# Attention rows and router logits from one product per block, with the x multiply one step earlier

### What does this kernel compute?

```python
# attention: q, k, v are (2, 8, 768, 64); n_global = 8, n_local = 96
scores = q @ k.T / sqrt(64) + bias          # bias: -slope of the head * distance
scores = where(keep, scores, -1e9)          # first n_global keys, and the last n_local
a = exp(scores - max); a = a / (sum(a) + 1e-9)
x = (a @ v) as rows of 512 = 8 heads * 64   # 1536 tokens
# a mixture of 8 experts, one per token
logits = x @ w_gate                         # 512 x 8
e = argmax(logits);  weight = softmax(logits)[e] * sigmoid(x @ w_output_gate)[e]
x = weight * (relu(x @ w1[e]) @ w2[e])      # 512 -> 1024 -> 512
# a gated product
out = ((x @ w_a) * (x @ w_b)) @ w_out       # 512 -> 1536 -> 512
```

### Which lines change?

Each block of `oT` is multiplied once, with 160 columns side by side: a unit matrix (128 columns, which gives the turned-back rows) and the gates (32). GpSimd writes the unit columns once; the gates are loaded behind them, in pieces of 128 bytes. Results of a tile lie in two PSUM banks, four pieces 256 apart; two tiles in turn use banks 0 and 1, or 1 and 2, of a tensor of four banks; rank sits in the gaps of bank 1. VectorE's x multiply is issued in the ninth step and not the tenth. TensorE waits for x in three more places.

```diff
-        wg = at("wg", [P, PAIRS, 4 * E], F32, att + 61 * KB)
+        wg = at("wg", [P, PAIRS, P + 4 * E], F32, att + 58 * KB + 512)
...
-        score_ps = [pb[0], pb[1], half[2]]
+        score_ps = [pb[0], pb[1], half[3]]
         probT_ps = [pb[2], pb[3]]
-        o_ps = [half[0], half[1]]
-        logit_ps = half[3][:, 0:H * 2 * E]
-        rank_ps = half[3][:, 256:256 + E]
-        closed_ps = half[3][:, 256 + E:256 + 2 * E]
+        o_ps = [half[0], half[2]]
+        both_ps = [wide[:, 0:1024].rearrange("p (c n) -> p c n", c=PAIRS),
+                   wide[:, 512:1536].rearrange("p (c n) -> p c n", c=PAIRS)]
+        rank_ps = half[1][:, 192:192 + E]
+        closed_ps = half[1][:, 192 + E:192 + 2 * E]
...
-        LAG_DEN, LAG_COPY, LAG_LOGIT, LAG_CHOICE, LAG_X, LAG_REXP, LAG_RANK = 6, 7, 7, 8, 10, 9, 11
+        LAG_DEN, LAG_COPY, LAG_LOGIT, LAG_CHOICE, LAG_X, LAG_REXP, LAG_RANK = 6, 7, 7, 8, 9, 9, 11
...
-                        sp.dma_start(wg[:], wg_d).then_inc(s_gates, 16)
+                        sp.dma_start(wg[:, :, P:P + 4 * E], wg_d).then_inc(s_gates, 16)
...
+            for c in range(PAIRS):
+                G.tensor_copy(wg[:, c, 0:P], ident[:]).then_inc(s_units, 1)
...
                         pe.wait_ge(s_choice, 2 * it + t + 1)
+                        pe.wait_ge(s_x, 2 * it + t + 1)
...
                         pe.wait_ge(s_oc1, 2 * it + t + 1)
-                        for k in range(KD):
-                            nc.tensor.transpose(o_ps[t % 2][:, k * P:(k + 1) * P], oT[:, k, :], ident[:])
                         if not first or t:
+                            pe.wait_ge(s_x, 2 * it + t)
                             pe.wait_ge(s_rankc, 2 * it + t)
...
                         for c in range(PAIRS):
-                            last = nc.tensor.matmul(logit_ps[:, c * 4 * E:(c + 1) * 4 * E], oT[:, c, :],
-                                                    wg[:, c, :], start=True, stop=True)
+                            last = nc.tensor.matmul(both_ps[t % 2][:, c, 0:P + 4 * E], oT[:, c, :], wg[:, c, :],
+                                                    start=True, stop=True)
                         last.then_inc(s_lg, 1)
...
-                        nc.vector.tensor_tensor(x_cur[:, par, 0:DM].rearrange("p (h d) -> p h d", h=H),
-                                                o_ps[par].rearrange("p (h d) -> p h d", h=H),
-                                                rden[:, par, :].unsqueeze(2).broadcast_to([P, H, D]),
-                                                ALU.mult).then_inc(s_x, 1)
+                        nc.vector.tensor_tensor(x_cur[:, par, 0:DM].rearrange("p (c h d) -> p c h d", c=PAIRS, h=2),
+                                                both_ps[par][:, :, 0:P].rearrange("p c (h d) -> p c h d", h=2),
+                                                rden[:, par, :].rearrange("p (c h) -> p c h", h=2).unsqueeze(3)
+                                                .broadcast_to([P, PAIRS, 2, D]), ALU.mult).then_inc(s_x, 1)
```

More of the change, by code:

```diff
@@ L164, in build @@
         pb = [psum(f"bank{i}") for i in range(4)]
-        pw = [psum("wide0", (P, 1024)), psum("wide1", (P, 1024))]
-        half = [pw[0][:, 0:512], pw[0][:, 512:1024], pw[1][:, 0:512], pw[1][:, 512:1024]]
-        score_ps = [pb[0], pb[1], half[2]]
+        wide = psum("wide", (P, 2048))
+        pw = [wide[:, 0:1024], wide[:, 1024:2048]]
+        half = [wide[:, 512 * i:512 * i + 512] for i in range(4)]
+        score_ps = [pb[0], pb[1], half[3]]
         probT_ps = [pb[2], pb[3]]
-        o_ps = [half[0], half[1]]
-        logit_ps = half[3][:, 0:H * 2 * E]
-        rank_ps = half[3][:, 256:256 + E]
-        closed_ps = half[3][:, 256 + E:256 + 2 * E]
+        o_ps = [half[0], half[2]]
[3 more added lines that the diff above has]
+        closed_ps = half[1][:, 192 + E:192 + 2 * E]
         count_ps = pb[0][:, 0:E]
@@ L188, in build @@
         s_gates = sem("gates_loaded")
+        s_units = sem("unit_columns_made")
         s_wide = sem("numbers_as_floats")
@@ L625, in keep_warm @@
                 for _ in range(n):
-                    nc.tensor.matmul(half[3][:, 0:P], ones[:], ones[:], start=True, stop=True)
+                    nc.tensor.matmul(half[1][:, 0:P], ones[:], ones[:], start=True, stop=True)
             keep_warm(WARM_UP)
@@ L735, in steps @@
                             pe.wait_ge(s_gates, 16)
+                            pe.wait_ge(s_units, PAIRS)
                         pe.wait_ge(s_oc1, 2 * it + t + 1)
-                        for k in range(KD):
-                            nc.tensor.transpose(o_ps[t % 2][:, k * P:(k + 1) * P], oT[:, k, :], ident[:])
                         if not first or t:
+                            pe.wait_ge(s_x, 2 * it + t)
                             pe.wait_ge(s_rankc, 2 * it + t)
@@ L780, in _ @@
             pe.wait_ge(s_x, T)
+            pe.wait_ge(s_rankc, T)
             nc.tensor.matmul(count_ps, ones_r[:], chosen_sum[:, T % 2, :], start=True, stop=True).then_inc(s_count, 1)
@@ L1083, in unscale @@
                 dve.wait_ge(s_lg, tt + 1)
-                V.tensor_tensor(scaled[:], logit_ps.rearrange("p (h e) -> p h e", h=H),
-                                rden[:, par, :].unsqueeze(2).broadcast_to([P, H, 2 * E]), ALU.mult).then_inc(s_lgc, 1)
+                V.tensor_tensor(scaled[:].rearrange("p (c h) e -> p c h e", h=2),
+                                both_ps[par][:, :, P:P + 4 * E].rearrange("p c (h e) -> p c h e", h=2),
+                                rden[:, par, :].rearrange("p (c h) -> p c h", h=2).unsqueeze(3).broadcast_to(
+                                    [P, PAIRS, 2, 2 * E]), ALU.mult).then_inc(s_lgc, 1)
             def add_heads(tt, par):
```

### Where does the old version spend its time?

The page is one execution under the profiler, slowest core; times in us unless marked ns, Lnnn a source line. Parts: engine busy times, 40 slices in busy tenths (PEclk is TensorE's granted clock), DMA queues, the critical chain, the costliest instruction groups (busy, mean ns, idle before and its releaser), DMA issues.

```text
span 633.0 us, 10533 instructions
## 1 busy us (share of the span) xinstructions
PE 609.6 (96%) x3282; PEld 494.9 (78%) x3283; DVE 273.9 (43%) x657; ACT 264.3 (42%) x503; POOL 102.2 (16%) x203
## 2 busy tenths in 40 slices
PE   8899999988999999998999999999999999999995
PEld 6677666767888888886888888888888888888884
DVE  7688888784464455455437311121111121111110
ACT  4688887555564565565455111132111122111112
POOL 7244334510001000104005000004000002000002
PEclk9899999999999999999999999999999999999998
DMA  8899788567856765766704000003000001000001
GB/s 237 262 290 267 234 258 245 203 205 278 300 176 188 262 214 166 240 243 249 296 34 133 1 1 0 1 4 129 0 0 0 0 0 66 0 0 0 0 0 66
DMA packets 37434, 83.06 MB, mean 131 GB/s; under 512 B 3104, under 2 KB 14496, under 8 KB 37024
## 3 DMA queue, kind: packets, MB, share of 16 engines
q0 software_dynamic: 13552, 55.09, 25.0%
q1 hardware_dynamic: 23856, 27.65, 14.8%
HBM read 65.37 MB, written 17.36 MB: 131 GB/s over the span
## 4 chain that ended last, share of the span: by engine, by line
PE 77%; DVE 8%; ACT 4%; DMA 4%; issue 3%; POOL 1%; DVEq 0%; ACTq 0%; POOLq 0%; SPq 0%
PE wide L642 14%; PE wide L644 14%; PE wide L643 14%; PE bank L642 9%; PE bank L644 9%; PE bank L643 9%; DVE score L1149 3%; ACT prob L894 2%; PE wide L744 2%; DMA k_sb<-k_in 2%; DMA raw<-wab_in 2%; PE bank L703 1%; DVE wbuf L1234 1%; PE wide L681 1%; DMA slot_x<-x_sorted 1%
## 5 line engine op out<-in xcount | busy, mean ns | idle before, releaser
L644 PE MATMUL wide<-ffn_xT,wbuf 128*128 128x512 f32 x288 | 112.0, 389 | 0.0
L642 PE MATMUL wide<-ffn_xT,wbuf 128*128 128x512 f32 x288 | 112.0, 389 | 0.0
L643 PE MATMUL wide<-ffn_xT,wbuf 128*128 128x512 f32 x288 | 112.0, 389 | 0.0
L1343 DVE TENSOR_TENSOR prod<-wide,a_sb 128x512 f32<-128x512 f32 x36 | 24.9, 691 | 195.4 <-ACT a_sb L1008 195.4
L1008 ACT ACTIVATE a_sb<-wide 128x512 f32<-128x512 f32 x36 | 21.5, 597 | 187.4 <-PE wide L644 187.4
L1234 DVE TENSOR_TENSOR wbuf<-raw,wbuf 128x2048 f32 (+1 forms) x36 | 80.9, 2288 | 37.0 <-ACT wbuf L917 36.0
L917 ACT ACTIVATE wbuf<-raw 128x2048 f32 (+1 forms) x36 | 67.0, 1907 | 19.4 <-issue 7.1
L644 PEld LDWEIGHTS wide<-ffn_xT,wbuf 128*128 128x128 f32 x288 | 54.1, 188 | 11.2
L643 PEld LDWEIGHTS wide<-ffn_xT,wbuf 128*128 128x128 f32 x288 | 54.1, 188 | 11.2
L642 PEld LDWEIGHTS wide<-ffn_xT,wbuf 128*128 128x128 f32 x288 | 54.1, 188 | 11.2
L894 ACT ACTIVATE prob<-score,negmax 128x256 f32<-128x256 f32 x96 | 47.8, 501 | 21.5 <-DVE negmax L1149 21.5
(11 more groups left out here) (188 smaller groups left out, 1023.1 us busy)
## 6 DMA issues: line engine op xcount, KB each, us to landing
raw<-w_in POOLq DMA_DIRECT2D x12, 2048.0 KB, 9.7
raw<-w_in POOLq DMA_DIRECT2D x16, 512.0 KB, 5.9
raw<-wab_in POOLq DMA_DIRECT2D x3, 2048.0 KB, 10.3
k_sb<-k_in SPq DMA_DIRECT2D x12, 448.0 KB, 6.6
slot_x<-x_sorted SPq DMA_DIRECT2D x17, 257.0 KB, 2.7
y_sorted<-slot_y SPq DMA_DIRECT2D x16, 257.0 KB, 6.6
y_sorted<-zeros SPq DMA_DIRECT2D x12, 257.0 KB, 4.8
q_sb<-q_in SPq DMA_DIRECT2D x12, 256.0 KB, 5.0
```

The lines of the kernel that those rows point to most:

```text
L642: nc.tensor.matmul(out, left[0], right[0], start=first, stop=False)
L643: nc.tensor.matmul(out, left[0], right[1], start=False, stop=False)
L644: return nc.tensor.matmul(out, left[1], right[0], start=False, stop=last)
L1343: V.tensor_tensor(prod[:, f % 2, :], ab_ps[f % 2][1], a_sb[:], ALU.mult).then_inc(s_g, 1)
```

### How fast was the old version?

| what | value |
|---|---|
| time, median of three (lowest to highest) | 633.49 us (632.84 to 635.42) |
| the profiled execution: its time, its span | 634.83 us, 633.0 us |
| TensorE matmul, busy | 609.6 us (96%) |
| TensorE weight load, busy | 494.9 us (78%) |
| VectorE / ScalarE / GpSimd, busy | 273.9 / 264.3 / 102.2 us |
| chain that ended last, by engine | PE 77%, DVE 8%, ACT 4%, DMA 4% |

### What happened to the run time?

Change in run time: +0.87%.

The changed kernel took 641.08 us (median of 12 runs, 638.20 to 645.54) against 635.61 us (12 runs, 631.92 to 638.70) of the kernel before: a ratio of 1.0087, 95% interval 1.0056 to 1.0118, some 5.5 us slower. The forecast was 635.0 us, 630.0 to 638.0, from a kernel at 633.5: the direction of the sum was right, its size was not. Medians count every run, but ratios leave out slow ones, more than 1.5% above the fastest of their kernel: three of twelve with the rank apart and x in the tenth step (0.998 with them, 0.9951 without), and one of six with x in the tenth step and the bank shared.

The account below looks back on a forecast made before the run. The changed stage was taken as paced by a per-tile loop through VectorE, with logits following the rank read. Tiles gain 0.0 to 0.05 us, lose 0.14 to 0.29 us; 1 to 3 us slower in sum, 635.0 us, from 630.0 to 638.0.

Parts of the forecast that it names:

- the direction of the sum: Whole kernel: about eleven tiles not hidden by the first loads add up to 1 to 3 us slower.
- the wide product behind the rank read: Tile loop: eight wider passes following the rank read come 0.135 to 0.14 us apart; the last ends some 0.14 us later.
- the late copy: Tile loop: the earlier x multiply delays a score and, through ScalarE, the copy of the attention, by up to 0.15 us.
- The total of the loop: Each tile gains 0.0 to 0.05 us and loses 0.14 to 0.29 us.
- the rank read paces the logits: Tile loop: logits start once the rank bank is read; TensorE waited 0.23 us in one tile, started 0.06 us after in another.
- over about eleven tiles the sum is 1 to 3 us, partly taken up by waits for transfers behind the stage: Tiles not hidden by the first loads: 1 to 3 us slower in sum, partly absorbed by transfer waits after the stage.
- The way to the other side: Rival: TensorE's queue sets the loop; twelve tiles each keep about 0.4 us, about 629 us; faster by over 0.5%: chance 0.25.

### Why was the prediction wrong, and where its sum went short?

**The main cause.** The joint product's many columns pushed the rank, which had shared a bank with the logits alone, into a bank that also holds x. So either x is read early, or the rank waits for x, and both cost time. As made, with x early, a tile took 9.20 us (8.92 us before) and the kernel 641.08 us, 1.0087 of the kernel before (1.0056 to 1.0118). With x put back late and the bank shared, a tile took 9.28 us and the kernel 1.0122 (1.0064 to 1.0180). With x put back late and the rank in unused columns of a score bank, the joint product left as it is, a tile took 8.51 us and the kernel 632.56 us, 0.9951 (0.9919 to 0.9983). Between the last two only the place of the rank differs, and it is worth 0.77 us a tile. The gain of the last over the kernel before is small beside the spread of the runs (629.17 to 639.33 against 631.53 to 639.15 us).

**The step "the wide product behind the rank read loses 0.14 us a tile, and the late copy up to 0.15 us".** The total of the loop came out as forecast: 0.28 us more a tile against 0.14 to 0.29 us. Its terms did not. The x multiply, 0.69 us of VectorE right before the bias and maxima that TensorE's scores wait for, was allowed 0.15 us. The move alone, in the kernel before, made a tile 9.16 us, 0.24 us more, and the kernel 1.0055 (1.0025 to 1.0086); the scores waited 7.1 us in all for VectorE there, as in the changed kernel, and 1.0 us before. The product was charged 0.14 us. It came out 0.27 us longer (1.35 against 1.08 us), as its passes came 0.15 us apart and not 0.135 to 0.14 (0.115 us in the share of 160 to 128 columns would be 0.144); yet on top of the move it added only 0.04 us a tile. So the total fell into the range by luck: one term too small and one too large nearly cancel.

**What held: the rank read paces the logits.** In every second tile of the changed kernel the product starts right behind the reading of the rank, 0.14 us after it in the tile at 85 us, and with x late and the bank shared in seven of ten tiles (0.14 to 0.15 us). With the rank apart and x still early every second product starts before that reading has ended, and a tile takes 9.02 us and not 9.20 us.

**What the forecast did not weigh: the waits added with the bank.** The change puts two waits for x and one for the rank's reader on TensorE, and the forecast gave them no term. Put back to the tenth step with the bank still shared, x makes the rank product wait 0.66 us in each of ten tiles. So neither place of x is good in this layout. The Trainium skill, "PSUM — Partial Sum Buffer", section "PSUM bank collisions raise a hardware error", asks that PSUM be guarded by bank and quadrant of partitions (by bank in the simple version) and not by address: engines that touch different columns of one bank must still be kept apart. The waits of the change follow that rule; no run here left them out, so the collision itself was not seen.

**The step that failed: "over about eleven tiles the sum is 1 to 3 us, partly taken up by waits for transfers behind the stage".** Here the size failed. First, the end of attention had no term: from the last logits to the count of tokens 4.96 us pass, 3.93 us before, because the rank waits for x and the count for the rank's reader, with 0.16 and 0.36 us idle, and the product is longer; with the rank apart it is 4.35 us. Second, the waits behind do the opposite of taking up. With the last tile's x multiply repeated twice in the kernel before, a delay of 1.42 us, the kernel took 639.21 us, 1.0071 (1.0040 to 1.0102), about 4.5 us more. TensorE's idle time before the rows of the second and the third slot grew from 2.25 to 4.42 us there, and to 5.11 us in the changed kernel. The chain of the kernel before showed a 7.13 us transfer of the third slot's rows on it, 8.93 us in the changed kernel; a transfer on the chain doesn't absorb a delay of what issues it. With the rank apart and x still in the ninth step the idle time is 2.53 us and the kernel 1.0034 (1.0001 to 1.0067).

**The sum as measured.** Of some 5.5 us, the loop is about 3 us (2.95 us in the traces, tiles 1 to 11), the end of attention 1.0 us, and the rest, about 1.5 us, lies in the stage behind. The first two are read from single executions and the last is a difference. Why those rows land later than their issue alone explains, whether behind the weight pieces or the blank rows that share the transfer engines, was not tried and stays open.

**The way to the other side** was put as TensorE's queue setting the loop, so that each tile keeps 0.4 us, 629 us in all. It is not what happened to the change. The run with the rank apart and x late comes near to it, 0.41 us a tile and 3 us by the median. But there the product was also freed from the reading of the rank, for which the logits of the kernel before had waited (0.23 us of idle time in one tile, a start 0.06 us behind it in the next). No run has the rank apart without the joint product, so how much of the 0.41 us each of the two gives is not shown.

### What carries over to other kernels?

When a product is made wider, look at what its columns push together in PSUM: where waits go by bank, as here, a bank whose tenants have different readers ties these readers and the writer into one order, and an operation moved to satisfy it (here a 0.69 us multiply) may land on the path that the merge was to shorten. Count each new wait of a diff as a term, and try the new tenant in spare columns of a bank whose users already come in the right order. And a delay at the hand-over between two stages can be worth more than itself (here about 4.5 us for 1.42 us) where the next stage starts with transfers that the last result issues; price it by delaying the hand-over alone.

### What did the runs show of the hardware?

TensorE's clock after short idle times was not the same each time. In the changed kernel idle times of 2.80 and 2.31 us were followed by passes at half the rate; four transposes took 1.11 us where they take 0.66 us. With the delayed end of attention, 2.51 and 1.91 us of idle time were followed by 0.66 us, and so were 2.39 and 2.03 us in the changed kernel with x back in the tenth step. Busy time by stretch of the changed kernel (stretch, its length, busy us and instructions of each engine, granted clock, share and rate of the DMA engines):

```profile
135.00:140.00 5.00, 4.68 (x17) 3.91 (x18) 3.60 (x4) 3.54 (x4) 0.00 (x0) 0.66 0.49 185
...
155.00:160.00 5.00, 4.29 (x15) 3.58 (x16) 1.76 (x2) 0.69 (x2) 0.76 (x1) 0.66 0.58 187
```

The mean granted clock of 0.66 in these two stretches mixes 1.2 and 2.4 GHz; from 125 to 135 us and from 140 to 155 us it was 1.00. In the chain the passes at 1.2 GHz came 0.43 us apart and those at 2.4 GHz 0.23 us, and the way from the third slot's rows to the next transposes took 163.19 - 155.71 = 7.48 us, 156.60 - 150.62 = 5.98 us in the kernel before: 1.5 us for one such fall, as an estimate. So some of the 8.1 us between the two spans is a lower clock in one execution. Whether the other executions of the changed kernel lost it too, one profile doesn't tell, and it shows such a loss as if it belonged to the change.
